# Router search in an attention, mixture-of-experts and MLP kernel: wider digits, counted one token tile to a matmul

## What was changed

In the trips the search uses four digits of 7 bits and one of 4 bits (128 and 16 thresholds) where it had seven digits of 5 bits or fewer (32 thresholds). A counting matmul takes one token tile (24 for a digit) where it took four side by side (6 for a digit), and the regrouping of the counts by quarter (a copy and four matmuls) is gone. So a digit has two TensorE visits, not three. VectorE compares in two halves of 12 token tiles, placed by HALF and READY. The one-hot rows of the list have a place each, and their 24 matmuls stand in one visit. The search of the first expert keeps its digits; ahead of the loop a table of the first 128 thresholds is made.

```diff
-            OG = 12
             DIGIT, DIGITS = 5, 6
             JN = 2 ** DIGIT
-            QT = 4
+            LOOP_SHIFTS = [25, 18, 11, 4, 0]
+            LOOP_JNS = [P, P, P, P, 16]
...
-            onehot = sbuf("onehot", [P, OG, P], BF16, ctx)
-            passes = onehot[:, 0:TT * JN // P, :].rearrange("p a (b j) -> p (a b) j", j=JN)
+            onehot = sbuf("onehot", [P, TT, P], BF16, ctx)
...
-            FINAL = 3 * (DIGITS + 1)
-            RI = FINAL + 3
+            FINAL = 2 * len(LOOP_SHIFTS)
+            RI = FINAL + 2
             NEXT = 2
-            READY = [("h", 23), ("a", 23), ("h", 0), ("h", 2), ("h", 3), ("a", 1), ("h", 4), ("h", 5), ("a", 3), ("h", 6), ("h", 7), ("a", 5),
-                     ("a", 6), ("h", 8), ("h", 10), ("a", 8), ("a", 9), ("h", 12), ("a", 10), ("a", 11), ("h", 14),
-                     ("a", 12), ("h", 16), ("h", 18), ("h", 19)]
-            SUMMED = [("a", 22), ("a", 23), ("h", 1), ("a", 0), ("h", 3), ("a", 1), ("a", 2), ("h", 5), ("a", 3), ("a", 4), ("h", 7), ("a", 5),
-                      ("a", 7), ("h", 9), ("h", 10), ("h", 11), ("a", 9), ("h", 12), ("h", 13), ("a", 11), ("h", 14),
-                      ("a", 13), ("a", 15), ("a", 16)]
+            READY = [("h", 23), ("a", 23), ("h", 2), ("a", 1), ("a", 3), ("h", 7), ("h", 8), ("a", 8), ("h", 12), ("h", 13),
+                     ("h", 14), ("h", 16), ("h", 18)]
+            SUMMED = [("a", 22), ("a", 23), ("h", 3), ("h", 4), ("h", 6), ("a", 5), ("h", 10), ("h", 11), ("a", 10), ("a", 11),
+                      ("h", 15), ("h", 17)]
+            HALF = {0: ("h", 22), 2: ("h", 0), 4: ("a", 2), 6: ("a", 6), 8: ("h", 12), 11: ("a", 13)}
...
+                def first_table(l):
+
+                    l(dve.tensor_scalar(first_thr[:], stepsJ[:], LOOP_SHIFTS[0], -2 ** 31, ALU.logical_shift_left, ALU.bitwise_xor))
+                    l(dve.tensor_scalar(thrJ[:], first_thr[:], 31, 0x7fffffff, ALU.arith_shift_right, ALU.bitwise_and))
+                    l(dve.tensor_tensor(first_thr[:], first_thr[:], thrJ[:], ALU.bitwise_xor))
+                    l(dve.memset(first_thr[:, 0:1], 0x7f7fffff))
...
+                    if k < FINAL and k % 2 == 0:
+                        at_least(TT // 2, TT, thrJ if d else first_thr, LOOP_JNS[d]).then_inc(t_in, 1)
+                    elif k < FINAL:
+                        flagged(LOOP_JNS[d], psR[0:LOOP_JNS[d], 64:64 + NE]).then_inc(t_in, 1)
+                    elif k == FINAL:
+                        l(dve.tensor_reduce(sm[:, 0, 0:1], psR[:, 96:96 + NE], AX.X, ALU.max))
+                        chosen(l, psR[:, 96:96 + NE], FC * r + 2).then_inc(t_in, 1)
+                    elif k == FINAL + 1:
+                        list_part(TT // 2, TT).then_inc(t_in, 1)
+                    else:
+                        listed(l, psR[:, 128:128 + 2 * CT])
+
+                def exchange_half(r, k, at, link=link_loop):
...
                     if k == 0:
                         best_values(l)
-                        at_least(0, TT, first_thr).then_inc(t_in, 1)
-                    elif k < FINAL and k % 3 == 1:
-                        dve.tensor_copy(spread[:], psR[:, 0:QT * NE]).then_inc(t_in, 1)
...
+                        at_least(0, TT // 2, first_thr, LOOP_JNS[0])
+                    elif k < FINAL:
                         l(dve.tensor_reduce(sm[:, 0, 0:1], psR[:, 96:96 + NE], AX.X, ALU.max))
...
+                        j0 = 0 if d == len(LOOP_SHIFTS) - 1 else 1
+                        l(dve.tensor_scalar(thrJ[:, j0:LOOP_JNS[d]], stepsJ[:, j0:LOOP_JNS[d]], LOOP_SHIFTS[d], key[:, 0:1], ALU.logical_shift_left, ALU.bitwise_xor))
+                        at_least(0, TT // 2, thrJ, LOOP_JNS[d])
+                    else:
                         l(positions(l, psR[:, 112:116]))
-                        list_part(0, OG).then_inc(t_in, 1)
...
+                        list_part(0, TT // 2)
...
                 first_expert()
+                first_table(lambda ins: link(ins, lambda n: n))
+                exchange_half(1, 0, lambda n: n, link)
                 exchange(1, 0, lambda n: n, link)
                 exchange(1, 1, lambda n: n, link)
...
                     pe.wait_ge(t_in, RI * (r - 1) + k + 1)
-                    if k < FINAL and k % 3 == 0:
-                        for t in range(0, TT, QT):
-                            last = pe.matmul(psR[:, 0:QT * NE], passes[:, t:t + QT, :].rearrange("p t j -> p (t j)"), isbest[:, t:t + QT, :].rearrange("p t e -> p (t e)"),
-                                             start=(t == 0), stop=(t == TT - QT), skip_group_check=True)
-                    elif k < FINAL and k % 3 == 1:
-                        for n in range(QT):
-                            last = pe.matmul(psR[0:JN, 64:64 + NE], ident16[:, n * JN:(n + 1) * JN], spread[:, n * NE:(n + 1) * NE],
-                                             start=(n == 0), stop=(n == QT - 1), skip_group_check=True)
+                    J = LOOP_JNS[min(k // 2, len(LOOP_JNS) - 1)]
+                    if k < FINAL and k % 2 == 0:
+                        for t in range(TT):
+                            last = pe.matmul(psR[0:J, 64:64 + NE], onehot[:, t, 0:J], isbest[:, t, :],
+                                             start=(t == 0), stop=(t == TT - 1), skip_group_check=True)
                     elif k < FINAL:
-                        last = pe.matmul(psR[:, 96:96 + NE], ones[0:JN, :], flags[:], start=True, stop=True, skip_group_check=True)
+                        last = pe.matmul(psR[:, 96:96 + NE], ones[0:J, :], flags[0:J, :], start=True, stop=True, skip_group_check=True)
                     elif k == FINAL:
                         last = earlier()
                     else:
-                        g = k - FINAL - 1
-                        last = slots(g * OG, (g + 1) * OG)
+                        last = slots(0, TT)
```

More of the change, by code:

```diff
@@ L687, in attention_moe_mlp @@
             minus_slope = sbuf("minus_slope", [P, GC], F32, ctx)
-            OG = 12
             DIGIT, DIGITS = 5, 6
             JN = 2 ** DIGIT
-            QT = 4
-            assert QT * JN == P and TT % QT == 0
-            tk = sbuf("token_table", [P, NE * TT], F32, ctx)
+            LOOP_SHIFTS = [25, 18, 11, 4, 0]
+            LOOP_JNS = [P, P, P, P, 16]
+            assert all(2 ** (a - z) == j for a, z, j in zip([32] + LOOP_SHIFTS, LOOP_SHIFTS, LOOP_JNS))
             best = sbuf("best", [P, TT], F32, ctx)
             rt = sbuf("router_rows", [P, 10, TT], F32, ctx)
-            past = sbuf("past_edge", [P, CT + 1, TT], F32, ctx)
             edges = sbuf("edges", [P, CT + 1], F32, ctx)
@@ L700, in attention_moe_mlp @@
             isbest = sbuf("is_best", [P, TT, NE], BF16, ctx)
[L701 to L706, removed]
+            thrJ = sbuf("digit_thresholds", [P, P], I32, ctx)
+            stepsJ = sbuf("digit_steps", [P, P], I32, ctx)
+            flags = sbuf("digit_flags", [P, NE], BF16, ctx)
+            first_thr = sbuf("first_thresholds", [P, P], I32, ctx)
             iota_far = sbuf("iota_far", [P, NE], F32, ctx)
@@ L715, in attention_moe_mlp @@
             iota_c = sbuf("iota_c", [P, P], F16, ctx)
-            onehot = sbuf("onehot", [P, OG, P], BF16, ctx)
-            passes = onehot[:, 0:TT * JN // P, :].rearrange("p a (b j) -> p (a b) j", j=JN)
+            onehot = sbuf("onehot", [P, TT, P], BF16, ctx)
+            tk = onehot[:, TT - 2:TT, :].rearrange("p a b -> p (a b)")[:, 0:NE * TT]
+            past = onehot[:, TT - 1, 0:(CT + 1) * TT].rearrange("p (c t) -> p c t", t=TT)
             who = sbuf("who", [P, TT, 2], BF16, ctx)
@@ L775, in attention_moe_mlp @@
             LAG = 2
-            LINKS = 58
+            LINKS = 50
             ORDER = []
@@ L785, in attention_moe_mlp @@
                     ORDER += [("a", s - n) for n in range(LAG - 1, -1, -1)]
-            FINAL = 3 * (DIGITS + 1)
-            RI = FINAL + 3
+            FINAL = 2 * len(LOOP_SHIFTS)
+            RI = FINAL + 2
             NEXT = 2
-            READY = [("h", 23), ("a", 23), ("h", 0), ("h", 2), ("h", 3), ("a", 1), ("h", 4), ("h", 5), ("a", 3), ("h", 6), ("h", 7), ("a", 5),
-                     ("a", 6), ("h", 8), ("h", 10), ("a", 8), ("a", 9), ("h", 12), ("a", 10), ("a", 11), ("h", 14),
-                     ("a", 12), ("h", 16), ("h", 18), ("h", 19)]
-            SUMMED = [("a", 22), ("a", 23), ("h", 1), ("a", 0), ("h", 3), ("a", 1), ("a", 2), ("h", 5), ("a", 3), ("a", 4), ("h", 7), ("a", 5),
-                      ("a", 7), ("h", 9), ("h", 10), ("h", 11), ("a", 9), ("h", 12), ("h", 13), ("a", 11), ("h", 14),
-                      ("a", 13), ("a", 15), ("a", 16)]
+            READY = [("h", 23), ("a", 23), ("h", 2), ("a", 1), ("a", 3), ("h", 7), ("h", 8), ("a", 8), ("h", 12), ("h", 13),
[3 more added lines that the diff above has]
+            HALF = {0: ("h", 22), 2: ("h", 0), 4: ("a", 2), 6: ("a", 6), 8: ("h", 12), 11: ("a", 13)}
             assert len(SUMMED) == RI and len(READY) == RI + 1
```

(88 more changed lines are left out.)

2 lines of the change are left out of this document (1 added, 1 removed).

## The computation

```python
logits = x @ w_gate
flat = logits.flatten()
order = np.argsort(-flat)
assigned = -np.ones(N, dtype=np.int64)
counts = np.zeros(E, dtype=np.int64)
for idx in order:
    tok, e = (int(idx) // E, int(idx) % E)
    if assigned[tok] >= 0 or counts[e] >= cap:
        continue
    assigned[tok] = e
    counts[e] += 1
...
for e in range(E):
    mask = assigned == e
    h = np.maximum(x[mask] @ w1[e], 0.0)
    out[mask] = h @ w2[e]
...
h = x @ w_in
g = np.maximum(h, 0.0) + alpha * np.minimum(h, 0.0)
return (g @ w_out).astype(np.float32)
```

## Where the time went without the edit

| | us |
|---|---|
| median of 3 runs | 1147.35 (1147.05 to 1147.56) |
| the profiled execution | 1148.89 |
| its span in the trace | 1146.9 |
| TensorE busy in the span | 1082.4 (94%) |
| VectorE busy | 609.1 (53%) |
| ScalarE busy | 470.1 (41%) |
| GpSimd busy | 431.4 (38%) |

### Profiler output for the unedited kernel

The page is one execution under the profiler, slowest core; times in us unless marked ns, Lnnn a source line. Parts: engine busy times, 40 slices in busy tenths (PEclk is TensorE's granted clock), DMA queues, the critical chain, the costliest instruction groups (busy, mean ns, idle before and its releaser), DMA issues.

```text
span 1146.9 us, 22000 instructions
## 1 busy us (share of the span) xinstructions
PE 1082.4 (94%) x7287; PEld 954.1 (83%) x7287; DVE 609.1 (53%) x1939; ACT 470.1 (41%) x1137; POOL 431.4 (38%) x422
## 2 busy tenths in 40 slices
PE   5999999429999999999999999999999999999997
PEld 4888888319888988898889898988898888889886
DVE  6887877564463456344634454454455444634462
ACT  4777777013334333433343333324333433343323
POOL 3777100034225522642353245324522552255225
PEclk9999999659999999999999999999999999999999
DMA  5888554122011301230121013011301130113012
GB/s 131 205 225 222 153 142 105 23 83 83 11 37 56 110 0 37 73 91 0 57 90 55 18 56 101 27 37 46 101 18 37 46 110 9 37 59 106 0 37 73
DMA packets 135613, 83.19 MB, mean 73 GB/s; under 512 B 83920, under 2 KB 118736, under 8 KB 135568
## 3 DMA queue, kind: packets, MB, share of 16 engines
q1 hardware_dynamic: 128928, 60.86, 19.4%
q0 software_dynamic: 6640, 21.76, 6.1%
HBM read 70.02 MB, written 12.58 MB: 72 GB/s over the span
## 4 chain that ended last, share of the span: by engine, by line
PE 73%; issue 3%; POOL 3%; DVE 2%; ACT 0%; POOLq 0%; DVEq 0%
PE b_bank L1266 24%; PE b_bank L1268 22%; PE b_bank L1267 22%; POOL out_dram L910 1%; POOL w_lo L870 1%; PE b_bank L1261 1%; PE b_bank L1241 1%; PE b_bank L1245 1%; PE b_bank L1231 1%; PE b_bank L1248 0%; PE b_bank L1219 0%; ACT x_gathered L969 0%; DVE onehot L1058 0%; DVE onehot L1036 0%; POOL x_gathered L880 0%
## 5 line engine op out<-in xcount | busy, mean ns | idle before, releaser
L902 POOL TENSOR_TENSOR hT_lo<-g,hT_hi 128x384 fp32r<-128x384 f32 x128 | 130.4, 1019 | 378.0 <-ACT hT_hi L957 377.8
L1200 DVE SCALAR_TENSOR_TENSOR g<-neg,minus_slope,g 128x384 f32<-128x384 f32 x128 | 80.1, 626 | 196.7 <-ACT neg L954 196.7
L1266 PE MATMUL b_bank<-yT_hi,wi_hi 128*128 128x384 f32 x512 | 178.6, 349 | 0.0
L1268 PE MATMUL b_bank<-yT_hi,wi_lo 128*128 128x384 f32 x512 | 172.1, 336 | 0.0
L1267 PE MATMUL b_bank<-yT_lo,wi_hi 128*128 128x384 f32 x512 | 171.7, 335 | 0.0
L1266 PE MATMUL b_bank<-wo_hi,hT_hi 128*128 128x512 f32 x384 | 154.9, 403 | 0.0
L1268 PE MATMUL b_bank<-wo_hi,hT_lo 128*128 128x512 f32 x384 | 151.1, 394 | 0.0
L1267 PE MATMUL b_bank<-wo_lo,hT_hi 128*128 128x512 f32 x384 | 151.1, 393 | 0.0
L953 ACT ACTIVATE g<-b_bank 128x384 f32<-128x384 f32 x128 | 62.9, 491 | 209.9 <-PE b_bank L1268 209.9
L870 POOL TENSOR_TENSOR w_lo<-w_stage,w_hi 128x512 fp32r<-128x512 f32 x66 | 85.0, 1288 | 88.2 <-ACT w_hi L918 87.8
L957 ACT ACTIVATE hT_hi<-g 128x384 fp32r<-128x384 f32 x128 | 67.2, 525 | 120.7 <-DVE g L1200 120.7
(11 more groups left out here) (184 smaller groups left out, 2091.8 us busy)
## 6 DMA issues: line engine op xcount, KB each, us to landing
w_stage<-in_moe_w_dram SPq DMA_DIRECT2D x134, 256.0 KB, 2.6
arena<-in_q_dram SPq DMA_DIRECT2D x24, 256.0 KB, 3.0
arena<-in_k_dram SPq DMA_DIRECT2D x24, 256.0 KB, 3.7
arena<-in_v_dram SPq DMA_DIRECT2D x24, 256.0 KB, 3.9
x_rows<-arena SPq DMA_DIRECT2D x24, 256.0 KB, 2.7
stage<-in_moe_w_in_dram POOLq DMA_DIRECT2D x16, 256.0 KB, 4.5
stage<-in_moe_w_out_dram POOLq DMA_DIRECT2D x16, 256.0 KB, 3.8
arena<-in_v_dram SPq DMA_DIRECT2D x16, 32.0 KB, 2.3
```

Of the source, the lines that this page charges most:

```text
L902: pool.tensor_tensor(hT[1][:, s % 3, :], g32[:, s % 2, :], hT[0][:, s % 3, :].bitcast(F32), ALU.subtract).then_inc(t_gr, 1)
L1200: dve.scalar_tensor_tensor(g32[:, s % 2, :], neg[:], minus_slope[:, g:g + 1], g32[:, s % 2, :], ALU.mult, ALU.add).then_inc(t_ga, 1)
L1266: pe.matmul(dst, stat[0], mov[0], start=first, stop=False)
L1268: return pe.matmul(dst, stat[1], mov[0], start=False, stop=last_)
```

## On the chip

Slower: a run takes 1.8% more time than it did.

The change makes the kernel slower: 1168.12 us (1167.37 to 1169.65) against 1147.45 us of the kernel before beside it, a ratio of 1.0177 with an interval of 1.0165 to 1.0189. The forecast was 1141 us.

What follows compares the result with a forecast made beforehand. TensorE was taken to bound each trip: 2.1 us saved, less 0.6 no gain and 0.3 stall, gives 1.2 us x 8 trips = 9 us; less 2 to 3 us ahead, net some 6 us, so 1141 us, range 1135 to 1149.

Steps and rivals of the forecast that it cites:

- TensorE is the limit and a visit costs what it inserts: In a trip: each search visit costs TensorE the time inserted between two big matmuls; old visits 7.3 us, new 5.2.
- VectorE gets more, but mostly there is slack: In the trips: longer VectorE comparisons mostly fit in slack, except 0.46 us at the dense part's entry; 0.3 us stall a trip.
- Two old visits, 0.6 us, lie before the weight part and are no gain: Before the third chunk's weights, where TensorE waits anyway: 0.6 of the 2.1 us saved a trip is no gain.
- The list in one visit saves 0.1 us: List matmuls in the trips: about 26 ns a matmul and 0.1 us a visit, with one list visit after the change.
- Ahead of the trips 2 to 3 us reach the first trip: Before the trips: wide table and comparison, 3.8 us for 0.96, precede the transposes; 2 to 3 us reach the first trip.
- The strongest way to slower: delayed dense operands, 1152 us: In the trips: longer VectorE visits delay dense operands 1.5 us a trip, ending near 1152 us; slower overall had chance 0.19.

## Afterwards

### Why the prediction was wrong

The main cause of the slowdown: a VectorE comparison with two operands in SBUF was put at the trip's start, where GpSimd issues three scatters of output rows, and the second scatter gets through only when the comparison is done. That scatter takes 2.43 us instead of 1.00, so the weight part that GpSimd makes behind it starts 1.45 us later, counted from the first scatter. TensorE waits 2.36 us for it instead of 0.61 (the other 0.3 us are the place of an old flag sum in that gap), and after that wait its granted clock is 0.50 for most of a step that then takes 3.72 us instead of 2.21. With the comparison two steps later alone, the changed kernel takes 1147.0 us instead of 1168.1. With an unused comparison of the same form and time put there into the kernel before, that one takes 1166.8 us instead of 1148.1.

The balance of a trip: 1.75 us more waiting for the weight part, 1.5 us for the clock, 0.97 us for the list, 0.17 us at the dense part, together 4.4 us; the measured trip is 2.78 us longer, so the search visits gave back about 1.6 us. The runs add up alike: 21.1 us go away when the comparison moves, 8.8 us more when the list visit does, and what is left is 10.1 us faster than the kernel before.

- *TensorE is the limit and a visit costs what it inserts: 0.71 us for 24 counting matmuls, 0.12 for a flag sum, 1.2 for the narrow last digit, 1.5 us a trip gained, 1.2 after a stall.* Right. The visits measured 0.70, 0.12 to 0.13 and 1.19 us. With both new waits taken away (comparison two steps, list visit one step later) the trip is 108.44 us against 109.78, 1.34 us less, and the kernel takes 1138.2 us against 1148.3. So the gain exists and was covered up. That this time lies near the forecast of 1141 us does not make the forecast right: it is another schedule.
- *VectorE gets more, but mostly there is slack.* This is the step that failed. It asked only which TensorE operand VectorE would deliver late, and looked at the entry of the dense part (0.3 us of stall forecast, 0.17 measured). What the longer comparison does to GpSimd was put at nothing, without a reason; the runs showed 3.25 us a trip there, 1.75 of waiting and 1.5 of low clock. That GpSimd's scatters lie just ahead of the weight part for which TensorE already waited 0.6 us stood in the trace before: a chain with no slack at all. A scatter made 0.38 us longer (by the unused comparison, begun 1.2 us earlier) made that wait 0.35 us longer.
- *Two old visits, 0.6 us, lie before the weight part and are no gain.* Right in kind, half in size: with the comparison moved away, TensorE waits 0.92 us there instead of 0.61. But the same wait was taken as a place where time can be hidden, and not as the sign of a chain on GpSimd that can grow.
- *The list in one visit saves 0.1 us.* The visit cost was as forecast; that its 24 one-hot rows must all be ready by then was put at nothing. TensorE waits 0.97 us a trip for them. With that visit one step later (beside the comparison moved) the kernel went from 1147.0 to 1138.2 us, 8.8 us for 8 trips.
- *Ahead of the trips 2 to 3 us reach the first trip.* Over-sized: from the first expert's last list operation to the first trip 1.6 us were added (12.21 against 10.62), and as that search ended 1.2 us sooner in the execution shown, the trips began only 0.4 us later.
- *The strongest way to slower: delayed dense operands, 1152 us.* The wrong chain and too small. It had VectorE delaying TensorE directly, and no share for the clock, which makes up 1.5 of the 3.25 us lost at a trip's start.

The cause is the operands and not VectorE's time: 1.86 us of operations that read PSUM, at the same place in the kernel before, left it at 1147.9 us. And with the thresholds in PSUM the changed kernel's own comparison on its own place took 3.19 us, and the kernel 1149.1 us.

The trace of the kernel before could have warned of this. Ahead of the trips GpSimd issues the gathers of the first expert's rows, and one of them begins under a comparison of two SBUF operands:

```profile
250.41 0.96 DVE L1058 TENSOR_TENSOR onehot<-best,first_thresholds 128x768 bf16<-128x768 f32 x1
250.80 1.47 POOL L880 DMA_INDIRECT x_gathered<-x_rows,idx_next  x1 [0.30 <-issue]
...
252.58 1.01 POOL L880 DMA_INDIRECT x_gathered<-x_rows,idx_next  x1 [0.30 <-issue]
```

It takes 1.47 us where the next takes 1.01, and ends 0.90 us after the comparison.

A page of the Trainium skill says it outright. SBUF — State Buffer, section "SBUF: two separate sides", states that VectorE and GpSimd share one pair of SBUF ports as an exclusive lock, which a VectorE instruction with two SBUF inputs holds for its whole length against a GpSimd instruction that reads SBUF. The runs agree: 2.43 and 2.55 us for a scatter begun under such a comparison, 0.99 and 0.97 us under operations that read PSUM.

For the clock, the Trainium skill's TensorE: Matmul & The Clock Gate, section "HAM oscillation — how this bites in real kernels", states that a wait for data can let the engine be throttled, so that the next stretch starts at the low clock. The trace agrees, with 0.50 after 2.36 us of waiting in all seven trips; behind the 2.14 us of the kernel with the unused comparison it did so in five trips of seven.

### What to carry to other kernels

When an operation on one engine is made longer or moved, list what every other engine does in that stretch, also those that get no data from it. A GpSimd that issues DMA there can be held up by the operand form of a VectorE instruction. Where the limiting engine already waits, even for 0.6 us, follow that wait back: the chain behind it may have no slack, as here, and a longer wait can cost twice, once as time and once in the clock of the matmuls after it.

### What the runs showed of the hardware that had not been expected

A scatter already begun isn't lengthened by a comparison of two SBUF operands that starts 0.1 us later (1.02 us), while one that begins under the comparison ends 0.87 to 0.88 us after it, in three kernels. So a shift of 1.2 us in the start of the same VectorE operation against the scatters made 16 us of difference in the whole kernel (1150.7 against 1166.8 us).

TensorE's granted clock stayed at 1.00 over waits of 0.96 us. Behind waits of 2.36 us it fell to 0.50 (1.2 GHz) in all seven trips, behind waits of 2.14 us in five of seven, in four of these only 0.3 to 1.0 us after the work had begun again. The engine was busy up to all of them; what decides is not shown.
